# Mixture-of-experts kernel: the second expert's weights requested, split and waited for in blocks of 256 feature columns

## The edit

For the expert at position 1 the eight pieces become the eight blocks of `EARLY_BLOCKS`: four "up" blocks of 256 feature columns over all 512 inputs and four "down" blocks, which are the w2 pieces as before. Bytes are the same; a contiguous run in memory is 256 floats (1 KB) for an "up" block, where a w1 piece has 1024 floats (4 KB). GpSimd requests the first four blocks, waits until position 0's weights are split, splits block 0, requests the other four, and splits those seven. TensorE waits before each group's `up` for that group's block, and no longer for four pieces at the start. Positions 2 to 7 keep their pieces.

```diff
--- before.py
+++ after.py
@@ -376,12 +376,19 @@
         def piece(w, slot, k):
             return w[:, slot * SLOT + k * PIECE:slot * SLOT + (k + 1) * PIECE]
 
-        def early_block(w, i):
+        def early_block(w, i, slot=0):
 
             kind, g = EARLY_BLOCKS[i]
             if kind == "down":
-                return piece(w, 0, KD + g)
-            return w[:, 0:W2AT].rearrange("p (k n) -> p k n", k=KD)[:, :, g * FT * P:(g + 1) * FT * P]
+                return piece(w, slot, KD + g)
+            return w[:, slot * SLOT:slot * SLOT + W2AT].rearrange("p (k n) -> p k n", k=KD)[:, :, g * FT * P:(g + 1) * FT * P]
+
+        def block_source(e, i):
+
+            kind, g = EARLY_BLOCKS[i]
+            if kind == "down":
+                return w_source(e, KD + g)
+            return w_pieces[bass.ds(e * PIECES, KD), :].rearrange("k (p n) -> p k n", p=P)[:, :, g * FT * P:(g + 1) * FT * P]
 
         def early_at(kind, g):
             return EARLY_BLOCKS.index((kind, g)) + 1
@@ -650,9 +657,28 @@
             pool.wait_ge(tables_ready, 1)
             e = pool.value_load(t_ord[0:1, 1:2], min_val=0, max_val=E - 1)
             pool.wait_ge(head.xb_in[1], 16)
-            load_weights(1, e, 1, w_source)
+
+            def load_block(i):
+                for w, landed in ((w_raw, raw_in[i]), (w_hi, hi_in[i])):
+                    dst = early_block(w, i, 1)
+                    if len(dst.shape) == 2:
+                        dst = dst.rearrange("p (k n) -> p k n", n=DM)
+                    pool.dma_start(dst, block_source(e, i)).then_inc(landed, 16)
+
+            def split_block(i):
+                pool.wait_ge(raw_in[i], 16)
+                pool.wait_ge(hi_in[i], 16)
+                pool.tensor_tensor(early_block(w_lo, i, 1), early_block(w_raw, i, 1), early_block(w_hi, i, 1).bitcast(F32),
+                                   ALU.subtract).then_inc(pieces_split, 1)
+
+            for i in range(KD):
+                load_block(i)
             pool.wait_ge(pieces_split, PIECES)
-            split_weights(1, 1)
+            split_block(0)
+            for i in range(KD, PIECES):
+                load_block(i)
+            for i in range(1, PIECES):
+                split_block(i)
             with pool.Fori(1, LONG // 2 + 1) as i:
                 for slot in range(2):
                     p = pool.snap(2 * i + slot)
@@ -1751,8 +1777,9 @@
                     if g == HGROUPS - 1:
                         mm.then_inc(sg.y_done, 1)
 
-            def unit(sg, n, slot, hi, lo, rows, w2_there, y_before, between=None, in_last=None):
+            def unit(sg, n, slot, hi, lo, rows, w2_there, y_before, between=None, in_last=None, w1_there=lambda g: None):
                 for g in range(HGROUPS):
+                    w1_there(g)
                     up(sg, n, slot, hi, lo, rows, g)
                     if g == 1:
                         pe.wait_ge(head.y_read, y_before)
@@ -1764,10 +1791,15 @@
 
             def do_head(p, slot, rows, next_rows, next_turns):
                 pe.wait_ge(head.xlo_ready, next_turns)
-                pe.wait_ge(pieces_split, PIECES * p + KD)
+                if p > 1:
+                    pe.wait_ge(pieces_split, PIECES * p + KD)
+
+                def w1_there(g):
+                    if p == 1:
+                        pe.wait_ge(pieces_split, PIECES + early_at("up", g))
 
                 def w2_there(g):
-                    pe.wait_ge(pieces_split, PIECES * p + (KD + g + 1))
+                    pe.wait_ge(pieces_split, PIECES * p + (early_at("down", g) if p == 1 else KD + g + 1))
 
                 def turn_next(t):
                     tiles = row_tiles(next_rows)
@@ -1778,7 +1810,7 @@
                     if t == 2 and len(tiles) > 3:
                         rows_there(head, next_turns, p + 2, 3)
 
-                unit(head, KF * p + KF, slot, x_hi, x_lo, rows, w2_there, tiles_before(p) + 1, turn_next)
+                unit(head, KF * p + KF, slot, x_hi, x_lo, rows, w2_there, tiles_before(p) + 1, turn_next, w1_there=w1_there)
 
             def second_part():
                 pe.wait_ge(head.xlo_ready, 4)
```

## The computation

```python
# x: (1536, 512); w1: (8, 512, 1024); w2: (8, 1024, 512); w_in: (512, 2048); w_out: (2048, 512)
top2 = np.argpartition(-noisy_logits, 2, axis=1)[:, :2]
for e in range(E):
    for k in range(2):
        mask = top2[:, k] == e
        h = np.maximum(x[mask] @ w1[e], 0.0)
        out[mask] += top2_w[mask, k, None] * (h @ w2[e])
h = out @ w_in
r = np.maximum(h, 0.0)
g = s * (r * r) + b
return g @ w_out
```

## The kernel as it stood

| | us |
|---|---|
| median of 3 runs | 680.85 (679.71 to 685.9) |
| profiled execution, its own time | 679.97 |
| span of the profiled execution | 678.3 |
| PE busy (TensorE matmul) | 661.9 (98% of the span) |
| POOL busy (GpSimd) | 308.7 (46%) |
| DVE busy (VectorE) | 270.6 (40%) |
| ACT busy (ScalarE) | 210.1 (31%) |

### Profiler output for the unedited kernel

One profiled execution on the slowest core, in us unless ns is written; L12 is line 12 of the kernel. 1 busy time (PEld: TensorE's weight loads), 2 busy tenths in 40 slices (PEclk: granted clock), 3 DMA queues, 4 the chain that ended last, 5 costly groups with the idle time before them and its releaser, 6 DMA issues.

```text
span 678.3 us, 10420 instructions
## 1 busy us (share of the span) xinstructions
PE 661.9 (98%) x4008; PEld 557.1 (82%) x4010; DVE 270.6 (40%) x624; ACT 210.1 (31%) x493; POOL 308.7 (46%) x278
## 2 busy tenths in 40 slices
PE   8999889999999999999999999999999999999998
PEld 4585778978898988889898888888888888888886
DVE  6677776241422316212212175663424235052230
ACT  3756963221311212111222224332224213251131
POOL 2536624768998585979899436002040020200000
PEclk9989979999999999999999999999999999999999
DMA  9997323899989593957988899802030020100001
GB/s 250 290 280 271 142 106 148 280 394 352 388 283 370 193 403 111 388 206 262 384 289 298 258 366 333 309 1 62 1 125 0 1 62 1 63 0 1 0 1 62
DMA packets 53128, 131.13 MB, mean 193 GB/s; under 512 B 6950, under 2 KB 8230, under 8 KB 53078
## 3 DMA queue, kind: packets, MB, share of 16 engines
q0 software_dynamic: 28080, 82.62, 34.6%
q1 hardware_dynamic: 24998, 47.83, 21.7%
HBM read 104.23 MB, written 25.41 MB: 191 GB/s over the span
## 4 chain that ended last, share of the span: by engine, by line
PE 85%; DMA 6%; DVE 2%; SPq 2%; POOL 1%; issue 1%; ACT 1%; POOLq 0%; ACTq 0%
PE ps L390 25%; PE ps L392 25%; PE ps L391 25%; DMA w_hi<-in_w_pieces_dram 3%; DMA wg<-in_w_gate_dram 3%; PE ps L1719 1%; PE ps L1653 1%; PE ps L1670 1%; SPq L353 1%; PE ps L1744 1%; PE ps L1578 1%; PE ps L1628 1%; PE ps L1745 1%; PE ps L1942 1%; DMA xb<-x_sorted 1%
## 5 line engine op out<-in xcount | busy, mean ns | idle before, releaser
L560 POOL TENSOR_TENSOR w_lo<-w_raw,w_hi 128x1024 fp32r<-128x1024 f32 x56 | 134.2, 2414 | 20.7 <-DMA w_hi<-in_w_pieces_dram 18.9
L390 PE MATMUL ps<-x_hi,w_hi 128*128 128x192 f32 (+7 forms) x256 | 85.8, 335 | 1.9 <-POOL w_lo L560 1.6
L753 ACT ACTIVATE h_hi<-ps 128x192 fp32r<-128x192 f32 (+7 forms) x64 | 31.0, 484 | 176.9 <-PE ps L392 176.9
L392 PE MATMUL ps<-x_hi,w_lo 128*128 128x192 f32 (+7 forms) x256 | 85.6, 334 | 0.0
L391 PE MATMUL ps<-x_lo,w_hi 128*128 128x192 f32 (+7 forms) x256 | 85.5, 334 | 0.0
L1500 DVE SCALAR_TENSOR_TENSOR sqr<-relu,sbb 128x512 f32<-128x512 f32 x48 | 36.2, 754 | 113.0 <-ACT relu L924 112.2
L391 PE MATMUL ps<-y_lo,w_hi 128*128 128x512 f32 (+1 forms) x200 | 76.1, 381 | 0.0
L390 PE MATMUL ps<-y_hi,w_hi 128*128 128x512 f32 (+1 forms) x200 | 76.1, 381 | 0.0
L392 PE MATMUL ps<-y_hi,w_lo 128*128 128x512 f32 (+1 forms) x200 | 76.1, 381 | 0.0
L390 PE MATMUL ps<-w_hi,g_hi 128*128 128x512 f32 x192 | 75.5, 393 | 0.0
L392 PE MATMUL ps<-w_hi,g_lo 128*128 128x512 f32 x192 | 74.8, 390 | 0.0
(11 more groups left out here) (242 smaller groups left out, 1186.6 us busy)
## 6 DMA issues: line engine op xcount, KB each, us to landing
w_raw<-in_w_pieces_dram POOLq DMA_DIRECT2D x56, 512.0 KB, 14.0
w_hi<-in_w_pieces_dram POOLq DMA_DIRECT2D x56, 512.0 KB, 15.0
x_sorted<-zrow SPq DMA_DIRECT2D x7, 896.0 KB, 13.9
xb<-x_sorted SPq DMA_DIRECT2D x22, 256.0 KB, 7.0
y_sorted<-ysb SPq DMA_DIRECT2D x22, 256.0 KB, 2.7
w_raw<-in_w_pieces_dram SPq DMA_DIRECT2D x8, 512.0 KB, 6.5
w_hi<-in_w_in_dram POOLq DMA_DIRECT2D x8, 512.0 KB, 7.8
w_raw<-in_w_in_dram SPq DMA_DIRECT2D x8, 512.0 KB, 9.2
```

The source lines that it names most:

```text
L390: pe.matmul(acc, l_hi, r_hi, start=start, stop=False, skip_group_check=True)
L392: return pe.matmul(acc, l_lo, r_hi, start=False, stop=stop, skip_group_check=True)
L560: pool.tensor_tensor(piece(w_lo, slot, k), piece(w_raw, slot, k), piece(w_hi, slot, k).bitcast(F32), ALU.subtract).then_inc(pieces_split, 1)
L753: act.activation(hi[:, i // FT % 2, i % FT, 0:rows], ps[:, i % FT, 0:rows], ACT.Relu).then_inc(sg.hhi_ready, 1)
```

## Measured

New time over old: 1.0055, so slower.

The changed kernel takes 685.55 us (median of 20 executions, 682.19 to 692.45), the kernel before 680.84 us in the same series (678.06 to 685.9). The ratio is 1.0055, with a 95% interval of 1.0034 to 1.0076: about 4 us slower, which is still less than 1%.

What follows compares the result with a forecast made beforehand. The prediction took TensorE, busy for 98% of the span, to bound the kernel almost everywhere. Closing its one gap gave 1.6 us less from a typical 680 to 680.5 us, with nothing added: 679.0 us, range 677.4 to 681.8.

Steps and rivals of the forecast that it cites:

- The gain of 1.6 us by an earlier start of the second expert: At the second expert's first matmul: TensorE's 1.58 us idle wait for the fourth split goes, 1.6 us less in total.
- 1 KB runs make GpSimd's last split about 4 us later: Second expert's "up" requests: 11 us of all engines become 15, so GpSimd's last split moves from 161.1 to about 165 us.
- The slack of 4.6 us: Third expert's fourth split, at 181.3 us, precedes TensorE's need at 187.54; less the 1.6 us earlier start, 4.6 us remain.
- No new wait inside this expert: Second expert: later blocks are wanted about one "up" or "down" group apart, slower than pieces arrived, so no new wait.
- The slower way that was named: Costlier packets or slower strided requests delay GpSimd's last split 10 us; third expert waits 5.4 us, kernel takes about 684.5.

## Looking back

### Why the prediction was wrong

The main cause of the slower time: GpSimd's weight splits, when they run back to back, can keep small gate arithmetic on VectorE from being done over several of them, and the change moved the two onto each other. TensorE waits for what stands behind that arithmetic in VectorE's queue. In the changed kernel one VectorE instruction on 12 columns was held for 10.96 us, until the last of eight splits for the third expert was through, TensorE stopped for 3.40 us, and 2.51 us went in the second expert in the same way. With only that gate arithmetic moved, to behind the turns of the third expert's rows, where at most the last split of a run is beside it, the changed kernel took 678.96 us instead of 687.02 on the same chip, faster than the kernel before (681.37).

- **The forecast** was 679.0 us, within 677.4 to 681.8, a gain of 1.6 us; measured were 685.55 us beside 680.84.
- **The gain of 1.6 us by an earlier start of the second expert, right.** Its first matmul waited 1.58 us for the fourth split and now doesn't wait: the stretch in front of it went from 23.48 to 21.75 us. With the gates moved in both kernels the ratios to the kernel before are 0.9952 with the change and 0.9975 without; the difference of 0.23% is 1.6 us, but the intervals overlap, so that it is the traces that show this gain.
- **1 KB runs make GpSimd's last split about 4 us later, right in its size, and in part by luck.** It started at 163.53 us instead of 158.70, 4.8 us later, or 4.2 us counted from the start of the first expert's second part. With contiguous 4 KB blocks, and all else as changed, it started at 158.79 and the kernel took 679.66 us. In the stretch of these loads 2048 packets of 1 KB took 62 ns each in the mean, where 512 packets of 4 KB took 176 ns: (2048 x 62 - 512 x 176) / 16 = 2300 ns of all 16 engines. The prediction had estimated the packets rightly (60 and 180 ns), but counted 4096 of 1 KB for 1024 of 4 KB, twice what the trace shows to have changed, so its 4 us isn't borne out as a sum. The 2.3 us are about half of what was measured; what the rest consists of wasn't settled.
- **The slack of 4.6 us, "just enough", the step that failed.** The prediction took the time between the third expert's fourth split and TensorE's need of it as all that GpSimd's lateness could use up. For the weights it held: the third expert's fourth split ended at 185.3 us and TensorE wanted it at 189.1, and there is no wait for weights. But the slack was reckoned between GpSimd and TensorE alone, as if GpSimd's lateness could reach TensorE only by the weights. It reached it by VectorE. GpSimd sent its requests 4.8 us later, but the first piece landed at 171.2 us as before, and GpSimd began to split only at 175.75; from then on every piece had landed before its turn. So it had nothing to wait for between splits, and the gaps of about 0.1 us in which VectorE had got its turn were gone. The kernel before with GpSimd made late by two further subtractions, and no blocks at all, took 688.91 us (ratio 1.0096): the lateness is enough. With the gate arithmetic moved as well it took 680.63 us (0.9990): the lateness costs nothing measurable without the gates. With gaps forced between the splits of the changed kernel the hold fell to 2.11 us and the third expert from 46.00 to 40.74 us, and the kernel took 682.52 us (1.0019): what costs there is that the splits are gapless.
- **"No new wait inside this expert", the second, wrong.** The weights come in time, but the second expert starts in another place of GpSimd's schedule. In the kernel before, TensorE started it when the fourth split was done, and since the fifth piece hadn't landed yet, VectorE's gate arithmetic beside that start met an idle GpSimd (0.16 and 0.19 us). Now a split runs at that moment (2.22 and 2.15 us). TensorE stopped for 2.51 us. This collision varies: in a second profile of the changed kernel only the latter instruction was held (1.90 us, and TensorE stopped for 0.21), and in that with contiguous blocks the two took 0.24 and 0.19 us.
- **The slower way that was named, wrong in its mechanism.** It had the last split slip by 10 us and the third expert wait for weights. The time it gave (684.5 us) was near, for another reason.
- **The clock** added to the stop: behind the 3.40 us nine matmuls ran at 1.2 GHz (0.36 us apart for 0.197; the granted clock was 0.82 and 0.75 in the two stretches of 4 us), 1.5 us more. The third expert's loss of 5.27 us is mostly these two.

The Trainium skill has a part of the mechanism. SBUF — State Buffer, section "Who interferes with whom", says that VectorE and GpSimd share a pair of SBUF ports, and that a VectorE instruction with two SBUF inputs contends with a GpSimd instruction that reads SBUF, the later one being blocked until the other is done. By that rule `gap<-top`, with two inputs in SBUF, must wait for a running split, and the trace agrees: 0.16 us without a split beside it, 2.22 us with one, ending 0.02 us behind it. The same section counts copies and operations with one tensor and a scalar among those that can take both port pairs; the trace agrees here too, with 10.96 us for `gap<-gate` and 2.25 us for the copy. The instructions that make `h_lo` read one operand from PSUM; one of 0.55 us at 207.51 us of the kernel before ran inside a split (207.42 to 209.81), unhindered. What the section says is about the time of one instruction; that a run of gapless GpSimd instructions holds VectorE over four boundaries between them (five in the kernel before made late, three in the repeated profile) only the traces here show.

What stays open: why VectorE was let in between two gapless splits in the repeated profile of the changed kernel (8.49 us, at the fourth boundary) and not before the last was done in the other two. Also, the kernel before with the gates moved has a ratio of 0.9975 (0.9945 to 1.0005), though its profile shows no stop to be removed. Perhaps some of its executions have one; no profile caught one.

### What to carry to other kernels

Slack, the time that an engine can be late at no cost, has to be reckoned for every engine that shares something with the one that gets later, not only for the consumer of its results: here two splits' worth of lateness in the kernel before was free for the weights and cost 0.96% of the kernel by way of small instructions on VectorE. Small VectorE work with its inputs in SBUF, off the critical path itself but ahead of critical work in VectorE's queue, belongs where GpSimd has no long series of instructions; where it can't be moved, one wait between GpSimd's instructions can bound the hold to one of them (2.11 us for 10.96 here). And when a change makes an engine's inputs arrive before it asks for them, or makes it ask later for inputs that arrive at the old time, its waits vanish, and with them the gaps that others lived on.

### What wasn't expected of the hardware

- GpSimd's instructions that run back to back can hold VectorE over their boundaries: a run of eight splits of about 2.4 us held a waiting VectorE instruction for up to 14.04 us, through five boundaries between splits. In one of three such profiles it was let in without a gap, after 8.49 us. A gap of 0.08 us (the splits with a wait between them) let it in at the first boundary. Without gaps splits start 2.36 us apart, with them 2.48 to 2.51.
- The run length of a request shows more than its packets do: blocks in runs of 1 KB had their last piece landed 163.4 - 122.1 = 41.3 us after the first request, the same blocks in runs of 4 KB 158.7 - 122.5 = 36.2 us, while the time of their packets differs by an estimated 2.3 us (above).
- Single profiles differ by up to 8 us in the part ahead of the experts, whose code is the same in all of them (121.0 to 128.8 us at the first expert's second part), as much as the largest effect here. Stretches between two fixed matmuls agreed to 0.05 us (40.73 to 40.78 us for the third expert in ten profiles without a stop).
